# The first loads of an attention stage split in halves and spread over two queues

### What does this kernel compute?

```python
for c in range(nc):                       # chunks of 32, left 16, right 8
    q_c = q[:, :, c_start:c_end]
    k_full = np.concatenate([mem_k, k[:, :, l_start:r_end]], axis=2)
    v_full = np.concatenate([mem_v, v[:, :, l_start:r_end]], axis=2)
    scores = scale * np.matmul(q_c, k_full.transpose(0, 1, 3, 2))
    scores = scores - np.max(scores, axis=-1, keepdims=True)
    a = np.exp(scores)
    a = a / (np.sum(a, axis=-1, keepdims=True) + 1e-09)
    out[:, :, c_start:c_end] = np.matmul(a, v_full)
...
x = attn_out.transpose(0, 2, 1, 3).reshape(B * S, H * D)
x = moe(x)            # skip if x @ w_skip <= 0, else x + gate * relu(x @ w1[e]) @ w2[e]
return np.maximum(np.maximum(x @ w1, x @ w2), x @ w3) @ w_out
```

### Which lines change?

The queries, keys and values of the first two pairs are loaded in halves. The first half holds what the first group of a pair needs (384 columns of queries, 13 of 25 blocks of keys, 12 of 24 chunks of values), the second half has a semaphore of its own, for which TensorE waits at the second group. SyncE issues, for pair 0 and then pair 1, the first halves of queries and keys and then the second halves, and w9 after them. The values of pair 0 are issued by ScalarE, in four transfers, after its one zero fill; those of pair 1 by SyncE, in four, after w9. The zero fill of the keys of set 2 moves from ScalarE to VectorE.

```diff
+HALVED = 2
+QCUT = TPG * P
+CCUT = TPG * QT
+KCUT = (CCUT + 1) * (CHUNK + MEM)
...
+        s_qk_end = [sem(f"s_qk_end{i}") for i in range(HALVED)]
+        s_v_end = [sem(f"s_v_end{i}") for i in range(HALVED)]
...
+            def load_qk_part(n, q_part, k_part, done):
+                sp.dma_start(q_sb[n][:, q_part], qT[0, n][:, q_part]).then_inc(done, 16)
+                sp.wait_ge(s_zk[n], 2 if n == 0 else 1)
+                for h in range(2):
+                    sp.dma_start(k_sb[n][h:P:2, h, k_part], kT[0, n, h][:, k_part]).then_inc(done, 16)
...
-            sp.dma_start(q_sb[0][:, :], qT[0, 0]).then_inc(s_qk[0], 16)
-            load_k(0)
+            for n in range(HALVED):
+                load_qk_part(n, slice(0, QCUT), slice(0, KCUT), s_qk[n])
+                load_qk_part(n, slice(QCUT, S), slice(KCUT, KCOLS), s_qk_end[n])
             sp.dma_start(w9_sb[:, :, :], w9).then_inc(s_w9, 16)
-            for n in range(NPAIR):
-                load_v(n)
+            for n in range(HALVED - 1, NPAIR):
+                if n >= HALVED:
+                    load_v(n)
+                else:
+                    sp.wait_ge(s_zv[n], 2)
+                    for c0, c1, done in ((0, CCUT, s_v[n]), (CCUT, NCH, s_v_end[n])):
+                        for h in range(2):
+                            sp.dma_start(v_sb[n][h:P:2, h, c0:c1, :], vW[0, n, h][:, c0 * DV:c1 * DV]).then_inc(done, 16)
                 if n + 1 < NPAIR:
                     load_k(n + 1)
                     sp.dma_start(q_sb[(n + 1) % SETS][:, :], qT[(n + 1) // PAIRS, (n + 1) % PAIRS])\
...
             act.wait_ge(s_zt, 1)
-            for i in (1, 2):
-                act_copy(k_sb[i][:, :, :].rearrange("p h c -> p (h c)"), zero[:, :].to_broadcast([P, 2 * KCOLS]))\
-                    .then_inc(s_zk[i], 1)
+            act_copy(k_sb[1][:, :, :].rearrange("p h c -> p (h c)"), zero[:, :].to_broadcast([P, 2 * KCOLS]))\
+                .then_inc(s_zk[1], 1)
+            act.wait_ge(s_zv[0], 2)
+            for c0, c1, done in ((0, CCUT, s_v[0]), (CCUT, NCH, s_v_end[0])):
+                for h in range(2):
+                    act.dma_start(v_sb[0][h:P:2, h, c0:c1, :], vW[0, 0, h][:, c0 * DV:c1 * DV]).then_inc(done, 16)
             pipeline(act, attend)
...
             dve.memset(v_sb[1][:, 0, :, :], 0.0).then_inc(s_zv[1], 1)
+            dve.memset(k_sb[2][:, :, :], 0.0).then_inc(s_zk[2], 1)
...
                     if u == 0:
                         pe.wait_ge(s_qk[j], 48 * b + 48)
+                    elif isinstance(b, int) and b == 0 and j < HALVED:
+                        pe.wait_ge(s_qk_end[j], 48)
...
                     if u == 0:
                         pe.wait_ge(s_v[j], of * 32 + 32)
+                    elif isinstance(of, int) and of == 0 and j < HALVED:
+                        pe.wait_ge(s_v_end[j], 32)
```

### What did one profiled run look like?

The page is one execution under the profiler, slowest core; times in us unless marked ns, Lnnn a source line. Parts: engine busy times, 40 slices in busy tenths (PEclk is TensorE's granted clock), DMA queues, the critical chain, the costliest instruction groups (busy, mean ns, idle before and its releaser), DMA issues.

```text
span 673.9 us, 13069 instructions
## 1 busy us (share of the span) xinstructions
PE 651.8 (97%) x4864; PEld 542.4 (80%) x4864; DVE 460.1 (68%) x820; ACT 318.9 (47%) x504; POOL 174.6 (26%) x210
## 2 busy tenths in 40 slices
PE   4999989999999999999999999999999999999998
PEld 3778865788997999988888888888888888888886
DVE  4778867877666656798899873378889516888500
ACT  4445442556544555564455453345456424445311
POOL 7411222476675375405300012100000220000000
DMA  8999964767675587713601115121101111110011
GB/s 301 410 328 341 344 232 175 262 233 265 199 245 166 180 298 248 234 41 119 214 32 63 62 48 188 47 64 62 63 32 63 59 67 52 44 63 32 0 63 62
DMA packets 32505, 101.07 MB, mean 150 GB/s; under 512 B 6012, under 2 KB 6156, under 8 KB 32336
## 3 DMA queue, kind: packets, MB, share of 16 engines
q1 hardware_dynamic: 26288, 87.12, 37.6%
q0 software_dynamic: 6176, 13.41, 5.7%
HBM read 87.11 MB, written 16.80 MB: 154 GB/s over the span
## 4 chain that ended last, share of the span: by engine, by line
PE 89%; DVE 4%; DMA 2%; issue 2%; ACT 1%; another core or an unknown queue 1%; SPq 1%; DVEq 0%; ACTq 0%
PE ps_c L1620 9%; PE ps_c L1622 9%; PE ps_c L1621 8%; PE ps_b L1622 5%; PE ps_b L1620 5%; PE ps_b L1621 5%; PE ps_s L1490 4%; PE ps_h L1620 4%; PE ps_h L1622 4%; PE ps_h L1621 4%; PE ps_o L1505 4%; PE ps_y L1620 3%; PE ps_y L1621 3%; PE ps_y L1622 3%; PE ps_f L1622 2%; PE ps_f L1620 2%
## 5 line engine op out<-in xcount | busy, mean ns | idle before, releaser
L1215 DVE TENSOR_TENSOR w_lo<-raw,w_hi 128x1024 fp32r<-128x1024 f32 x64 | 79.5, 1254 | 42.1 <-ACT w_hi L837 33.7
L837 ACT ACTIVATE w_hi<-raw 128x1024 fp32r<-128x1024 f32 x64 | 67.8, 1060 | 47.6 <-PE ps_y L1622 26.2
L1238 DVE TENSOR_TENSOR u_lo<-u_f,u_hi 128x1792 fp32r<-128x1792 f32 x27 | 54.6, 2023 | 50.3 <-ACT u_hi L826 50.3
L1620 PE MATMUL ps_c<-c_hi,u_lo 128*128 128x512 f32 x216 | 85.2, 394 | 0.6
L1622 PE MATMUL ps_c<-c_hi,u_hi 128*128 128x512 f32 x216 | 84.2, 390 | 0.0
L1621 PE MATMUL ps_c<-c_lo,u_hi 128*128 128x512 f32 x216 | 84.2, 390 | 0.0
L1620 PE MATMUL ps_h<-x_hi,w_lo 128*128 128x256 f32 (+1 forms) x256 | 71.5, 279 | 1.7 <-DVE w_lo L1215 0.9
L1622 PE MATMUL ps_h<-x_hi,w_hi 128*128 128x256 f32 (+1 forms) x256 | 71.9, 281 | 0.0
L1621 PE MATMUL ps_h<-x_lo,w_hi 128*128 128x256 f32 (+1 forms) x256 | 71.9, 281 | 0.0
L777 POOL DMA_INDIRECT out<-f_out,order x16 | 17.6, 1100 | 207.5 <-ACT f_out L792 206.9
L792 ACT ACTIVATE f_u<-ps_c 128x512 f32<-128x512 f32 x58 | 34.6, 597 | 69.8 <-PE ps_c L1622 67.5
(11 more groups left out here) (240 smaller groups left out, 1504.3 us busy)
## 6 DMA issues: line engine op xcount, KB each, us to landing
raw<-wpack SPq DMA_DIRECT2D x64, 512.0 KB
u_f<-wunit SPq DMA_DIRECT2D x27, 512.0 KB, 3.3
v_sb<-vW SPq DMA_DIRECT2D x32, 390.0 KB, 5.3
k_sb<-kT SPq DMA_DIRECT2D x32, 250.0 KB, 4.9
q_sb<-qT SPq DMA_DIRECT2D x16, 384.0 KB, 6.0
x_dram<-x_buf SPq DMA_DIRECT2D x4, 1536.0 KB, 10.2
f_in<-x_dram SPq DMA_DIRECT2D x1, 2048.0 KB, 9.0
out<-f_out SPq DMA_DIRECT2D x8, 256.0 KB, 2.0
```

Of the source, the lines that this page charges most:

```text
L837: act.activation(w_hi[c % RING][:, :], raw[:, c % RAW, :], ACT.Copy).then_inc(s_whi, 1)
L1215: dve.tensor_tensor(w_lo[c % RING][:, :], raw[:, c % RAW, :], w_hi[c % RING][:, :].bitcast(F32), ALU.subtract).then_inc(s_wlo, 1)
L1238: dve.tensor_tensor(u_lo[n % UBUF][:, 1:8, :], u_f[n % UBUF][:, 1:8, :], u_hi[n % 2][:, :, :].bitcast(F32), ALU.subtract).then_inc(s_ulo, 1)
L1620: pe.matmul(out_, a_lo, b_hi, start=first, stop=False, skip_group_check=goes_on)
```

### How long did it take before?

| | |
|---|---|
| time, median of 3 executions | 672.6 us (672.38 to 673.28) |
| span of the profiled execution | 673.9 us |
| TensorE (PE) busy | 651.8 us, 97% |
| VectorE (DVE) busy | 460.1 us, 68% |
| ScalarE (ACT) busy | 318.9 us, 47% |
| GpSimd (POOL) busy | 174.6 us, 26% |
| DMA | 101.07 MB, mean 150 GB/s |

### Did it help?

New time over old: 1.0037, so close to no change.

| | before | with the change |
|---|---|---|
| time, median | 673.43 us (672.38 to 674.51, 6 executions) | 675.98 us (674.97 to 677.19, 6 executions) |
| ratio to before | | 1.0037, 95% interval 1.0024 to 1.0050 |
| span of the profiled execution | 673.9 us | 675.4 us |

The kernel became slower by 2.5 us (1.6 to 3.4 by the interval), where 1.9 us less was forecast. The forecast of 670.7 us was counted from 672.6 us, the median of the first three of the six executions before. In later measurements some executions of several kernels took at least 8 us longer, and the ratios leave them out, but for two with the six small transfers, as said there.

A forecast was written before the change was run, and what follows sets the result against it. The arrival of the first queries and keys was taken to bound the opening, TensorE the attention after it. Terms 1.9 + 0.2 - 0.2 gave 1.9 us less, from 672.6 us to 670.7 us, range 669.5 to 672.4.

The forecast's parts named there:

- the arrival of the first loads bounds the opening: Opening: first queries and keys bound the kernel; after about 18 us TensorE is nearly always busy, 11.92 of 12 us.
- when SyncE would issue: SyncE's queue in the opening: pair 1's first halves all issued at about 6.9 us, pair 2's queries at about 13.4 us.
- The first score: TensorE's first score matmul, at 5.86 us before: smaller keys gain 0.3 us at most, about 0.2 left after VectorE's fill.
- The zero fill on VectorE: Just ahead of VectorE's first maximum: about 1.8 us more work, leaving about 0.2 of the first score's 0.3 us gain.
- a gain of 1.9 us at the third group: Pair 1's score, at 12.32 us before: its first halves land at about 10.4 us, so it starts 1.9 us sooner.
- the sum: Opening's terms together: 1.9 us at pair 1's score, plus 0.2 at the first score, minus 0.2 for pair 2's queries.
- land near 16.6 us: Pair 2's queries, with the queue drained, land about when TensorE wants them (18.80 minus 2); 0.2 us counted lost.
- nothing later gives it back: After the opening: the 1.9 us gain stays, as attention is bound by TensorE and routing follows its last group.
- A way to slower: Pair 2's loads take 6 to 8 us, come at 20 us, 1.2 late; instruction stall follows: about 674.2 us, chance 0.07 slower.

### Why was the prediction wrong?

The main cause of the slowdown: halving the first loads gives SyncE six more transfers to issue ahead of pair 2's, and pair 2's queries land at 19.2 to 19.6 us. TensorE would have gone on to the fifth group of 384 query rows, the first of pair 2, at 16 to 18 us and cannot start it before. With pair 1's four value transfers taken off SyncE and everything else of the change kept, the kernel took 674.10 us against 676.50 us for the change on the same chip (1.0005 and 1.0042 times the kernel before). By the times, then, those four places in SyncE's queue are worth the whole loss. With pair 0 alone in halves, five transfers fewer ahead of pair 2's, it was 1.0017 times the kernel before (1.0000 to 1.0034). How the loss gets from the fifth group to the end is shown in part, as said under "left open".

Point by point:

- *Right: that the arrival of the first loads bounds the opening, and when SyncE would issue.* Pair 1's first halves were all issued by 7.1 us (forecast 6.9), pair 2's queries at 13.45 us (forecast 13.4). The first score was 0.6 us earlier (5.27 instead of 5.86 us), where 0.3 at most was forecast. The zero fill on VectorE, which runs until 7.35 us, took nearly all of it: the first maximum started at 7.53 us instead of 7.58, so 0.05 us was left where 0.2 was forecast.
- *Wrong: a gain of 1.9 us at the third group, the first of pair 1.* It started at 12.21 us instead of 12.32, and in a second pair of traces at 11.31 instead of 11.74. Two things stood in its way. First, pair 1's first halves were to land at 10.4 us; the last of these keys landed at 11.9 us (11.2 in the second trace), 5.6 us after its issue at 6.34 us. With pair 1's values moved to ScalarE it took 6.2 us, and the third group waited for it until 12.59 us. So at most 0.4 us was to be had in the first trace. Second, the sum took the first transpose to end at 10.31 us as before. But TensorE works in order, the second group's score stands ahead of that transpose, and its keys, the second half, landed at 9.94 us, where all keys of pair 0 had landed by 5.86 us. They are issued from 3.88 to 5.13 us, while ScalarE issues the values from 3.66 to 6.15 us. With those values cut to a twelfth, the second keys were there by 7.55 us, the transpose started at 9.38 us, pair 1's first keys landed at 9.6 us and the third group started at 10.19 us: the gain that was forecast is there when ScalarE's transfers are small. The forecast had counted the second queue as a relief only. The Trainium skill, "DMA: Bandwidth & Descriptors", section "Issuing engines are not separate DMA queues", says that transfers of all issuing engines run on the same 16 DMA engines and interleave; these traces agree, by the 2.4 us between 7.55 and 9.94 us.
- *Wrong, and the step that set the sign: pair 2's queries "land near 16.6 us", 0.2 us lost.* From issue to landing 3.2 us were assumed and 6.1 us measured (5.9 in a second trace), so that they landed at 19.55 us and TensorE stood idle for 1.46 us (2.96 in the second). The assumption was that the queue would be drained by then. Estimated from the rows: 148, 303 and 306 GB/s in the three stretches of 6 us bring about 3.3 MB by 14 us, while about 4.4 MB are issued by then (pairs 0 and 1 whole, w9, pair 2's keys and queries, by the sizes of the transfers); the missing 1.1 MB takes some 3.5 us at 306 GB/s, and the first keys, with little ahead of them, took 2.4 us from issue to landing. That makes 5.9 us. The Trainium skill, "DMA: Bandwidth & Descriptors", section "Anatomy of one DMA — SWDGE (gpsimd) path", gives about 2.0 us fixed plus the bytes at 436 GB/s for one transfer that GpSimd issues, which is another path than this one's; worked out from it, 130 KB take an estimated 2.3 us, and the 2.4 us here agree.
- *Wrong: "nothing later gives it back".* A way to slower had been named with this mechanism, a landing 6 to 8 us after the issue, at 674.2 us, but was given 7 chances in 100. It had the right reason for the wait and a still too small price. What it had follow, a further instruction stall, did not: TensorE's longest idle time put down to "issue" in attention is 0.7 us in the first traces before and after alike. The wait is longer the sooner TensorE is ready: 1.46 and 2.96 us in the two traces of the change and 3.90 us with pair 0's values cut down, while the fifth group starts at 19.59, 19.19 and 19.20 us. Behind the two longer waits TensorE fell back to half speed, and in the second trace of the change the sixth group came 4.09 us after the fifth instead of 2.57. With pair 0's values cut down, 2 us were gained at the third group and all of it was lost at the fifth.
- *Ruled out:* short rows as the cause of the wait (six transfers of 64 bytes added to the kernel before, with all rows of data as long as they were, made the fifth group wait 3.21 us and start at 19.14 us), and a cost of the second queue outside the span that would explain the loss (time and span differ by 1.7 to 1.8 us in the kernel before and in the change; only with eight transfers by ScalarE, the kernel that won the time back, is it 2.0 to 2.1 us).
- *Left open: the way from the fifth group to the end.* The last transpose of attention started at 99.96 and 99.20 us in two traces before and at 100.69 and 101.19 us in two with the change, 1.4 us apart on average, while the times are 2.5 us apart (1.6 to 3.4), and 2.8 us by the ratio of the later measurement. Much of the rest shows by the end of the routing: the experts' first matmul is 2.3 us apart on average (121.57 and 121.99, against 124.22 and 123.98 us). In that stretch TensorE ran below full clock in both traces of the change (granted 0.62) and in one of the two before (0.75, the other 1.00), which costs 1.2 us each time. Whether the late fifth group brings this about or it fell so in few traces is not shown. The kernel with pair 1's values moved has its gain there and not at the fifth group, which starts at 19.23 us in its one trace: the last transpose comes 0.1 to 0.6 us sooner than with the change, the experts' first matmul 1.8 to 2.0 us sooner. And six small transfers, which made the fifth group wait as in the change, cost 0.75 us in the averages without two executions of 682.6 and 682.7 us, so a late pair 2 alone is not shown to cost the whole 2.5 us.

### What carries over to other kernels?

Before splitting a load, count what the extra issues do to the first load that was not split: here six more at about 0.6 us each, on a queue that was ahead by 2.4 us (landing at 16.4 us, wanted at 18.8), used up all of that lead. Estimate a landing from the bytes that are issued and not yet moved, and not from an idle queue; and look at what stands ahead of the freed work in the engine's own order, since the second half then becomes the wait. If halves are wanted, the queue that issues them has to be relieved of other transfers, as the 2.4 us gained by moving four of them to ScalarE show. That brought the time back to that of before and no further: the transfers of the second queue share the rate with the first, and what was to be gained at the third group went to them.

### What did the runs show of the hardware that was not expected?

- The same program reached full TensorE speed at different times: in two traces of the change, 24 score matmuls of the fourth group took 0.86 us at 15.71 us and at 13.80 us, but the third group's took 1.51 us at 12.21 us and 1.42 us at 11.31 us; in both traces of the kernel before the fourth group still took 1.51 us at 15.3 to 15.9 us, while in the kernel with six small transfers, where TensorE had done the same work up to there, the third group took 0.86 us at 11.66 us. The granted clock in the rows reads 1.00 in these first stretches, so here the duration of one matmul tells the speed, not that column. The Trainium skill, "TensorE: Matmul & The Clock Gate", section "Part 1: The HAM clock gate (the "warmup" mystery)", has the same kernel measure different numbers of slow matmuls from run to run; these traces agree.
- Load waits of 2.96, 3.21 and 3.90 us at the fifth group were followed by some 3 us with matmuls at half speed (a granted clock of 0.72 from 18 to 24 us in all three), one of 1.46 us by none (1.00).
- A transfer of 64 bytes costs SyncE 0.35 us to issue, one of 120 to 390 KB over 64 or 128 partitions mostly 0.5 to 0.75 us.
- 22 matmuls added to the opening made the kernel before 0.45% slower (0.27 to 0.63%) although TensorE had been idle there; TensorE's idle time put down to "issue" grew at 24 us and later, far behind the added instructions. Why is not shown.
